# Block-causal attention with one score layout, transposed probabilities and stationary values

## What was changed

Attention now works in pairs of heads (16 of them). Scores are computed once, queries on the partitions; the masked value is -1e9, the maximum goes to ACT as the bias of the exponential, and the same instruction adds up the row sums. The probabilities are transposed by TensorE (14 or 15 transposes of up to 128x128 a head), and copied from PSUM to `probT` by ACT and DVE. The value product holds the value tiles stationary, 64 columns for each head, and streams the transposed probabilities; the two heads' results lie in partitions 0 to 63 and 64 to 127 of one PSUM bank. The output, now with the head dimension on the partitions, is copied to SBUF and transposed back (5 transposes a pair) before it is normalized. Keys and queries come with one load a head into one of four raw buffers, already doubled over the partitions by the host. POOL rounds both (the keys with the scale) and computes the queries' low part, DVE the keys' low part. The cosine and sine tables share memory with the raw buffers and are loaded after the last rounding. Copies of the attention's output into the layout of the MLP are ordered by 9 and 5 DMAs a batch in place of 5 and 9. Added and moved lines, with the old ones left out where the listing above shows them:

```diff
+        prob = sb("prob", [P, 2, PROB_COLS], stack=weights_late)
+        probT = sb("probT", [P, 2, PT_COLS], stack=weights_late)
...
+        row_sum = sb("row_sum", [P, 2, 2 * NT])
...
+        raw = sb("raw", [P, SLOTS, 2, S], stack=operands)
...
+        v_sb = sb("v_sb", [P, 2, NT, P], stack=attention)
+        out_t = sb("out_t", [P, S], stack=attention)
...
+        S_BANK = ((None, 3, 6, 2, 0), (None, 6, 2, 1, 4))
+        SMALL_BANK = 0
+        T_BANK = ((7, 3, 1, 3), (2, 6, 4, 5))
+        V_BANK = (0, 7)
+        OT_BANK = (5, 4)
...
+        def wait_operands(pe, p, h):
+            o = operand(p, h)
+            after(pe, low_keys[h], p)
+            pe.wait_ge(low_queries, 2 * p + h + 1)
+            pe.wait_ge(high_copied[o], 32 * ((2 * p + h) // SLOTS + 1))
...
+        def pe_scores(pe, p, h, t, free):
...
+            wait_operands(pe, p, h)
+            for semaphore, q in free:
+                after(pe, semaphore, q)
+            o = operand(p, h)
+            a = tile_start(t)
+            parts = [(0, S // 2), (S // 2, S)] if t == NT - 1 else [(0, max(width(t), 256))]
             for i, (c, d) in enumerate(parts):
...
+                for q, k in ((q_pair, k_pair), (q_mask, k_mask)):
+                    m = nc.tensor.matmul(psum[S_BANK[h][t] + i][:, 0:d - c], q[:, o, a:a + P], k[:, o, c:d],
                                          start=q is q_pair, stop=q is q_mask)
...
+        def pe_small_scores(pe, p, free):
...
+            for h in range(2):
+                o = operand(p, h)
+                for q, k in ((q_pair, k_pair), (q_mask, k_mask)):
+                    m = nc.tensor.matmul(psum[SMALL_BANK][HD * h:HD * h + HD, 0:HD], q[:, o, 0:HD].bitcast(F32),
+                                         k[:, o, 0:HD].bitcast(F32), start=q is q_pair, stop=q is q_mask)
+            m.then_inc(s_small, 1)
...
+        def dve_max(dve, p, h, t):
...
+            after(dve, s_done[h][t], p)
+            after(dve, exp_done[h][t], p - 2)
+            c = column(h, t)
+            nc.vector.tensor_reduce(neg_max[:, p % 2, c:c + 1], s_cols(h, t), AXY if t == NT - 1 else AX, ALU.max,
+                                    negate=True).then_inc(max_done[h][t], 1)
...
+        def act_exp(act, p, h, t):
...
+            after(act, max_done[h][t], p)
+            after(act, recip_done, p - 2)
+            for g in ({4: 0, 3: 1, 2: 2, 1: 2}[t], 3):
+                after(act, t_done[h][g], p - 1)
+            c = column(h, t)
+            dst, src = prob[:, h, prob_start(t):prob_start(t) + width(t)], s_cols(h, t)
...
+            nc.scalar.activation(dst, src, ACT.Exp, bias=neg_max[:, p % 2, c:c + 1], scale=1.0,
+                                 accum_out=row_sum[:, p % 2, c:c + 1]).then_inc(exp_done[h][t], 1)
...
+        def pe_transposes(pe, p, h, g, free):
...
+            for semaphore, q in free:
+                after(pe, semaphore, q)
+            bank = psum[T_BANK[h][g]]
+            if g == 3:
+                for t in range(1, NT):
+                    a = prob_start(t) + P * t
+                    m = nc.tensor.transpose(bank[0:HD, P * t - P:P * t], prob[:, h, a:a + HD], ident[:, :])
...
+                    for j in range(t):
+                        a = prob_start(t) + P * j
+                        m = nc.tensor.transpose(bank[:, at:at + P], prob[:, h, a:a + P], ident[:, :])
+                        at += P
+                if g == 1 and h:
+                    m = nc.tensor.transpose(bank[0:HD, at:at + P], prob[:, 0, 0:HD], ident[:, :])
+            m.then_inc(t_done[h][g], 1)
...
+        def move(eng, copy, p, h, g):
...
+            after(eng, t_done[h][g], p)
+            after(eng, pv_done[1], p - 1)
+            if g:
+                after(eng, pv_done[0], p - 1)
...
+            bank = psum[T_BANK[h][g]]
+            if g == 0:
+                m = copy(keys_of(h, tile_start(4), 4), bank[:, 0:4 * P].rearrange("p (j r) -> p j r", r=P))
...
+                m = copy(half_keys(h, 0, HD), bank[0:HD, :].rearrange("p (t r) -> p t r", r=P)[:, :, HD:P])
+            m.then_inc(moved[h][g], 1)
...
+        def pe_values(pe, p, half, free):
...
+            for h in range(2):
+                for g in ((1, 2, 3), (0, 1, 3))[half]:
+                    after(pe, moved[h][g], p)
+            for semaphore, q in free:
+                after(pe, semaphore, q)
+            a, b = ((0, SPLIT_COL), (SPLIT_COL, S))[half]
+            last = (2, 4)[half]
+            for j in range(last + 1):
+                q = max(a, P * j)
+                for h in range(2):
+                    m = nc.tensor.matmul(psum[V_BANK[half]][HD * h:HD * h + HD, q - a:b - a],
+                                         v_sb[:, s, j, HD * h:HD * h + HD],
+                                         probT[:, h, PT_STEP * j + q:PT_STEP * j + b], start=j == 0, stop=j == last)
+            m.then_inc(pv_done[half], 1)
...
+        def move_out(eng, copy, p, half):
...
+            after(eng, pv_done[half], p)
+            after(eng, ot_done, p - 1)
+            a, b = ((0, SPLIT_COL), (SPLIT_COL, S))[half]
+            copy(out_t[:, a:b], psum[V_BANK[half]][:, 0:b - a]).then_inc(out_done[half], 1)
...
+        def pe_out_rows(pe, p, free):
...
+            for half in range(2):
+                after(pe, out_done[half], p)
+            for semaphore, q in free:
+                after(pe, semaphore, q)
+            for t in range(1, NT):
+                nc.tensor.transpose(psum[OT_BANK[0]][:, P * t - P:P * t], out_t[:, tile_start(t):tile_start(t) + P],
+                                    ident[:, :])
+            nc.tensor.transpose(psum[OT_BANK[1]][0:HD, 0:P], out_t[:, 0:HD], ident[:, :]).then_inc(ot_done, 1)
...
+        def dve_recip(dve, p):
...
+            nc.vector.tensor_scalar(guarded[:, p % 2, :], row_sum[:, p % 2, :], 1e-9, None, ALU.add
+                                    ).then_inc(guard_done, 1)
+            dve.wait_ge(guard_done, 2 * p + 1)
+            nc.vector.tensor_scalar(guarded[0:HD, p % 2, 1:2], row_sum[HD:P, p % 2, 0:1], 1e-9, None, ALU.add
+                                    ).then_inc(guard_done, 1)
+            dve.wait_ge(guard_done, 2 * p + 2)
+            nc.vector.reciprocal(recip[:, p % 2, :], guarded[:, p % 2, :]).then_inc(recip_done, 1)
...
+        def dve_normalize(dve, p):
...
+            r = recip[:, p % 2, 2:2 * NT].unsqueeze(2).to_broadcast([P, 2 * NT - 2, HD])
+            nc.vector.tensor_tensor(x_raw[:, b % 2, q, 1:NT, :].rearrange("p t (h c) -> p (t h) c", h=2),
+                                    psum[OT_BANK[0]].rearrange("p (n c) -> p n c", c=HD), r, ALU.mult)
...
+        def dve_low_keys(dve, p, h):
...
+            nc.vector.scalar_tensor_tensor(k_pair[0:HD, o, :], raw[0:HD, o, 0, :], SCALE,
+                                           k_pair[0:HD, o, :].bitcast(F32), ALU.mult, ALU.subtract
+                                           ).then_inc(low_keys[h], 1)
@@ -585,14 +667,10 @@
...
-                    for r in (0, HD):
-                        sp.dma_start(k_raw[r:r + HD, h, :], kT[p, h]).then_inc(load_qk[h], 16)
-                        sp.dma_start(q_raw[r:r + HD, h, :], qT[p, h]).then_inc(load_qk[h], 16)
+                    sp.dma_start(raw[:, u % SLOTS, :, :], kq[u // 2, u % 2]).then_inc(load_raw[u % SLOTS], 16)
...
+                    sp.dma_start(v_sb[:, p % 2, :, :], v[p]).then_inc(load_v[p % 2], 16)
...
+                    p, odd = divmod(u - 3, 2)
+                    if p > 1 and odd == 0:
+                        for half in range(2):
+                            after(sp, pv_done[half], p - 2)
+                        load_values(p)
+                    if u and u - 1 + SLOTS < UNITS:
+                        sp.wait_ge(low_queries, u)
+                        sp.wait_ge(low_keys[(u - 1) % 2], (u - 1) // 2 + 1)
+                        load_head(u - 1 + SLOTS)
...
+                for h in range(2):
+                    after(sp, low_keys[h], PAIRS - 1)
+                sp.dma_start(cos_seq[:, :, :], seq_tab[0]).then_inc(tables_in, 16)
+                sp.dma_start(sin_seq[:, :, :], seq_tab[1]).then_inc(tables_in, 16)
...
+                flatten(B - 2)
                 flatten(B - 1)
@@ -693,18 +783,24 @@
...
+                def split(u):
...
+                    pool.wait_ge(load_raw[o], 16 * (u // SLOTS + 1))
+                    if p > 1:
+                        for t in range(1, NT):
+                            after(pool, s_done[h][t], p - 2)
+                        after(pool, s_small, p - 2)
+                    nc.gpsimd.tensor_scalar(k_pair[:, o, :], raw[:, o, 0, :], SCALE, 1.0, ALU.mult, ALU.mult
+                                            ).then_inc(rounded, 1)
+                    nc.gpsimd.tensor_scalar(q_pair[:, o, :], raw[:, o, 1, :], 1.0, 1.0, ALU.mult, ALU.mult
+                                            ).then_inc(rounded, 1)
                     pool.wait_ge(rounded, 2 * u + 2)
```

(203 more changed lines are left out.)

321 lines of the change are left out of this document (107 added, 214 removed).

## The program it belongs to

```python
# q, k, v: (4, 8, 576, 64) float32
scores = scale * q @ k^T                           # per batch and head, 576 x 576
mask   = block_i >= block_j                        # blocks of 64 positions
scores = where(mask, scores, -1e9)
scores = scores - max(scores, axis=-1)
attn   = exp(scores); attn = attn / (sum(attn, axis=-1) + 1e-9)
x      = (attn @ v), heads side by side            # (4, 576, 512)
u = x + real(fft(fft(x, axis=1), axis=2))          # first layer
x = u + relu(layernorm(u) @ w_ch1) @ w_ch2         # 512 -> 2048 -> 512
h = (x^T @ U @ V)^T; u = x + h                     # second layer
out = u + relu(u @ w2_ch1) @ w2_ch2
```

## The kernel as it stood

| | |
|---|---|
| profiled execution, its own time | 1184.84 us |
| its span | 1183.0 us |
| granted TensorE clock | 1.00 throughout |
| TensorE busy | 1162.7 us (98%) |
| busy from 20 to 240 us: PE, PEld, DVE, ACT, POOL | 219.3, 197.1, 117.3, 98.0, 122.7 us |
| rounding of keys or queries, L382 and L383, ACT | 0.67 us each |
| low part of keys or queries, L702 and L706, POOL | 1.42 us each |
| chain that ended last, share on TensorE | 96% |
| first attention matmul, first transform matmul | 14.5 us, 260.2 us |

### One profiled run, no edit

The page is one execution under the profiler, slowest core; times in us unless marked ns, Lnnn a source line. Parts: engine busy times, 40 slices in busy tenths (PEclk is TensorE's granted clock), DMA queues, the critical chain, the costliest instruction groups (busy, mean ns, idle before and its releaser), DMA issues.

```text
span 1183.0 us, 17391 instructions
## 1 busy us (share of the span) xinstructions
PE 1162.7 (98%) x6484; PEld 1022.7 (86%) x6484; DVE 368.6 (31%) x810; ACT 471.0 (40%) x902; POOL 661.8 (56%) x565
## 2 busy tenths in 40 slices
PE   4999999999999999999999999999999999999998
PEld 3888888876689999999999899598999989999997
DVE  2555555533363232322322221432212112121211
ACT  4444444421133443443444343344443444444332
POOL 4337474724356566666567566155556656655664
PEclk9999999999999999999999999999999999999999
DMA  9757575618010000000000043100000000000000
GB/s 220 172 149 190 150 183 144 143 36 274 1 46 1 1 2 1 1 1 1 0 0 0 0 125 125 36 1 1 27 1 27 1 1 27 0 27 0 27 1 27
DMA packets 58557, 64.02 MB, mean 54 GB/s; under 512 B 25777, under 2 KB 34995, under 8 KB 58493
## 3 DMA queue, kind: packets, MB, share of 16 engines
q1 hardware_dynamic: 58392, 62.85, 19.5%
q10 hardware_dynamic: 100, 0.32, 0.1%
HBM read 44.27 MB, written 4.72 MB: 41 GB/s over the span
## 4 chain that ended last, share of the span: by engine, by line
PE 96%; SPq 1%; DMA 1%; DVE 0%; ACT 0%; POOL 0%; issue 0%; POOLq 0%
PE scores_ps L419 34%; PE scores_ps L433 23%; PE bank L433 11%; PE bank L352 9%; PE scores_ps L324 5%; PE scores_ps L254 5%; PE scores_ps L1042 3%; PE scores_ps L448 1%; PE scores_ps L557 1%; PE scores_ps L1061 1%; DMA q_raw<-qT 1%; PE bank L1061 1%; PE scores_ps L1064 1%; SPq L620 0%; DMA batch_sel<-sel_tab 0%; PE bank L557 0%
## 5 line engine op out<-in xcount | busy, mean ns | idle before, releaser
L473 POOL TENSOR_TENSOR w_lo<-w_raw,w_hi 128x512 fp32r<-128x512 f32 x192 | 248.8, 1296 | 266.5 <-ACT w_hi L469 266.5
L504 DVE SCALAR_TENSOR_TENSOR h_lo<-scores_ps,h_hi 128x384 fp32r<-128x384 f32 x192 | 107.0, 557 | 545.3 <-ACT h_hi L500 545.3
L482 POOL TENSOR_TENSOR w_lo<-w_raw,w_hi 128x512 fp32r<-128x512 f32 x192 | 247.5, 1289 | 42.5 <-ACT w_hi L478 41.2
L419 PE MATMUL scores_ps<-inT_hi,w_hi 128*128 128x384 f32 x768 | 260.6, 339 | 0.0
L419 PE MATMUL scores_ps<-inT_hi,w_lo 128*128 128x384 f32 x768 | 258.7, 337 | 0.0
L419 PE MATMUL scores_ps<-inT_lo,w_hi 128*128 128x384 f32 x768 | 257.8, 336 | 0.0
L500 ACT ACTIVATE h_hi<-scores_ps 128x384 fp32r<-128x384 f32 x192 | 94.5, 492 | 265.2 <-PE scores_ps L419 265.2
L478 ACT ACTIVATE w_hi<-w_raw 128x512 fp32r<-128x512 f32 x192 | 121.0, 630 | 155.5 <-PE bank L433 155.5
L433 PE MATMUL scores_ps<-w_hi,h_lo 128*128 128x512 f32 x384 | 152.4, 397 | 0.0
L433 PE MATMUL scores_ps<-w_lo,h_hi 128*128 128x512 f32 x384 | 151.6, 395 | 0.0
L419 PEld LDWEIGHTS scores_ps<-inT_hi,w_hi 128*128 128x128 f32 x768 | 144.3, 188 | 7.2 <-issue 0.2
(11 more groups left out here) (104 smaller groups left out, 1469.5 us busy)
## 6 DMA issues: line engine op xcount, KB each, us to landing
k_raw<-kT SPq DMA_DIRECT2D x64, 144.0 KB, 3.0
q_raw<-qT SPq DMA_DIRECT2D x64, 144.0 KB, 3.0
v_sb<-v_tiles SPq DMA_DIRECT2D x32, 160.0 KB, 3.7
k_mask<-k_pair SPq DMA_DIRECT2D x32, 144.0 KB, 2.9
q_mask<-q_pair SPq DMA_DIRECT2D x32, 144.0 KB, 3.3
w_raw<-w1a SPq DMA_DIRECT2D x16, 256.0 KB, 5.4
w_raw<-w2a SPq DMA_DIRECT2D x16, 256.0 KB, 5.9
w_raw<-w1b SPq DMA_DIRECT2D x16, 256.0 KB, 2.7
```

Source lines behind the costliest of these rows:

```text
L419: m = nc.tensor.matmul(hid_ps[r][:, 0:CN], a[:, r, kd, :], b[:, parity, kd, :], start=kd == 0 and b is inT_hi and a is w1_hi, stop=kd == K ...
L473: nc.gpsimd.tensor_tensor(w1_lo[:, slab % 2, :, :], w1_raw[:, slab, :, :], w1_hi[:, slab % 2, :, :].bitcast(F32), ALU.subtract).then_inc(w ...
L482: nc.gpsimd.tensor_tensor(w2_lo[:, slab % 2, :], w2_raw[:, slab, :], w2_hi[:, slab % 2, :].bitcast(F32), ALU.subtract).then_inc(w2_lo_done, 1)
L504: nc.vector.scalar_tensor_tensor(h_lo[:, slab % 2, :], hid_ps[slab % 2][:, 0:CN], 0.0, h_hi[:, slab % 2, :].bitcast(F32), ALU.max, ALU.sub ...
```

## Forecast, written ahead of the run

TensorE was taken to bound attention: 15.0 us a pair of heads falling to 11.8 (10.5 of work plus 1.3 of waits) saves 51 us over 16 pairs, less 9 for fill and drain, net 42; predicted 1145 us, range 1122 to 1186.

## On the chip

Run time went down by 5.9%.

The changed kernel takes 1114.34 us (median of 4 runs, 1113.72 to 1114.48) against 1184.74 us in the same session: ratio 0.9405, 95% interval 0.9389 to 0.9421, 70.4 us less. The profiled execution took 1114.33 us, its span 1112.4 us. The clock stayed at 1.00.

The account below looks back on a forecast made before the run.

Parts of the forecast that it names:

- That TensorE bounds the stage: Attention, about 15 to 260 us: TensorE busy 98% of the span, with 96% of the chain of waits; other engines have room.
- The overlap, given a chance of 0.7: Value products: two heads' matmuls alternate between halves of the array's columns and overlap, costing 3.2 us a pair; chance 0.7.
- the strongest way to the other side: Column halves don't overlap: 13.7 plus 1.3 us a pair saves nothing, longer fill and drain stay, kernel about 1194 us.
- the serial values at 6.4 us a pair: Value products one after the other: 1,600 columns a head at 2.90 us per 5 x 289 plain float32 columns.
- TensorE's sum of 10.5 us a pair: Attention pair with overlap: scores 2.9, 64-row tiles 0.7, 34 transposes 3.7, values 3.2 us; without overlap 13.7.
- the hand-overs leave it about 1.3 us of waits: Attention pair: other engines near TensorE's time leave it about 1.3 us of waits, making 11.8 us a pair.
- The estimate of engines at 8 to 11 us a pair: Attention: POOL with rounding, ACT and DVE with copies and row sums, each 8 to 11 us a pair, under TensorE.
- The forecast's 11.8: Attention: us for a pair of heads including waits, 3.2 less than 15.0, saving 51 us over 16 pairs.
- filling it and draining it costs about 9 us: Ends of attention's longer pipeline of pairs: filling, then last exps, moves, values and output transposes, with the transform waiting; about 9 us.
- the sum of 1143: Whole kernel: 51 us saved over 16 pairs, about 9 us for fill and drain, net 42 us less; later layers untouched.

## Afterwards

### Why the prediction missed: right mechanism, the handovers and the ends of the pipeline overpriced

The forecast was 1145 us, range 1122 to 1186, faster with 0.78. The measured 1114.3 us is outside the range, on the side of a larger gain: 70.4 us against 39.8.

**Main cause of the gain.** TensorE sets most of the time of attention, and the change brings the time for two heads from 15.0 to 10.73 us, of which 10.35 are TensorE's own work. The larger share comes from the value products. Each of the two heads holds 64 columns stationary, and since their outputs lie in partitions 0 to 63 and 64 to 127, they run at the same time. With both heads' outputs forced into partitions 0 to 63 the values took 5.59 us a pair in place of 2.92 and the kernel 1160.0 us: 45.7 of the 70.4 us are this overlap. With the heads kept in their halves but run one after the other it took 1145.0 us, so the alternation in the program matters as well. The other 24.7 us (1184.7 to 1160.0) are the rest of the rewrite together, one score layout and 60 small value instructions less against 34 transposes more: without overlap a pair still takes 13.6 us in place of 15.0. They were not taken apart. The Trainium skill, "TensorE: Matmul & The Clock Gate", the table in "Why this matters for your kernels", says that matmuls whose outputs start at different 32-partition slices of PSUM run concurrently. An estimate from that page is that the values would halve, and this case's 5.59 against 2.92 us, 1.9 times, agrees.

**That TensorE bounds the stage** held in the main: it kept 96% of the chain of waits, and 10.35 of a pair's 10.73 us are its work. The MLP's 843.0 us did not move.

**The overlap, given a chance of 0.7,** came true; the strongest way to the other side, no overlap and 1194 us, was also mispriced. Without overlap the kernel took 1160.0 us, still faster than before. The forecast had priced the serial values at 6.4 us a pair from a product with 128 stationary columns; they measured 5.59. (It read that product's length, 2.90 us; from start to start, 265.67 to 268.50 us, it is 2.83, which gives 6.3.) It also had 1.3 us of waits a pair and 9 us for the ends, where little was lost.

**TensorE's sum of 10.5 us a pair** came out close, 10.35 us with most of the keys' low part taken off DVE, but in part by luck, since its errors cancel. The values cost 2.92 us and not 3.2, the transposes 3.38 and not 3.7, and the 64-row scores 0.38 and not 0.7: the outputs of the two heads lie in the two halves here too, which was overlooked, and both take as long as one head's did before (0.37, from 242.35 us on). The other scores cost 3.65 us and not 2.9. They were priced at 0.13 us for each 288 columns, but the first score product behind another kind of product takes about 0.24 us to the next start (124.43 to 124.66 us in the timeline after), and the new program changes kind many times in a pair. The kernel before shows the same 0.24 us (254.34 to 254.58).

**The failed step is "the hand-overs leave it about 1.3 us of waits".** The trace shows pairs of 10.33 to 10.92 us and one of 11.28, mean 10.73, so about 0.4. The estimate of engines at 8 to 11 us a pair was fair (DVE 8.7 to 10.6, ACT 7.9, POOL 9.1 to 9.9), but full engines next to TensorE did not mean long waits. The forecast's 11.8 less 10.73 is 1.07 us a pair, 17 us of the miss: about 15 by the waits and 2 by the sum.

What is left of the waits can be traced to one instruction. DVE computes the low part of head 1's next keys once a pair, before it normalizes. In all eight pairs of 10.90 to 10.92 us this instruction takes 1.87 or 1.88 us, in all five of 10.33 to 10.35 us 0.74 to 1.18; the remaining one took 11.28 us and waited 0.7 us for a DMA. Rows of DVE and of TensorE in a long pair:

```profile
118.20 1.88 DVE L462 SCALAR_TENSOR_TENSOR k_pair<-raw,k_pair 64x576 fp32r<-64x576 f32 x1
...
120.61 0.27 DVE L453 TENSOR_TENSOR x_raw<-banks_ps,recip 64x128 f32<-64x128 f32 x1
...
121.47 0.40 DVE L966 COPY probT<-banks_ps 64x256 f32<-64x256 f32 x1
```

```profile
121.03 0.52 PE L349 MATMUL banks_ps<-ident,prob 128*128 128x128 f32 x3
...
122.03 0.36 PE L269 MATMUL banks_ps<-k_pair,q_pair 128*128 128x256 f32 x1
```

TensorE's transposes at 121.03 us need a PSUM bank that DVE's normalization frees at 120.88, and its scores at 122.03 one that DVE's copy frees at 121.87. With this low part computed for 8 of 576 columns, twelve of 14 pairs took about 10.35 us and the kernel 4.0 us less. How thin the margin is, was shown by adding one maximum of 0.73 us a pair to DVE: 11.5 us more. Eight more transposes, 0.87 us a pair on TensorE, cost 9.3 us.

**The second failed step is "filling it and draining it costs about 9 us".** It was taken as an addition to the 15.0 us pairs, without pricing the same ends before. There, attention took 245.7 us for 32 x 7.50 = 240.0, so its ends cost 5.7 us. After, it takes 176.1 us for 16 x 10.73 = 171.7, so they cost 4.4 us. The ends became 1.3 us cheaper, not 9 dearer: 10 us of the miss. The drain is visible in the timeline after, with gaps of 0.6, 0.6 and 1.1 us in front of the last values, the last output transposes and the transform:

```profile
185.26 2.94 PE L400 MATMUL banks_ps<-probT,v_sb 128*64 128x320 f32 x32 [0.56 <-ACT probT L879]
188.80 0.63 PE L421 MATMUL banks_ps<-ident,out_t 128*128 128x128 f32 x4 [0.61 <-DVE out_t L966]
...
190.67 2.69 PE L1132 MATMUL banks_ps<-cos_seq,x_att 64*2 64x289 f32 x10 [1.14 <-DVE x_raw L453]
```

From the first score at 14.6 us to the first values at 25.9 are 11.3 us, 0.6 more than one pair's time, and from the values of the last pair but one to the transform 14.5, 3.8 more. That the ends came out cheaper than before is partly chance: in both kernels TensorE starts at about half its later pace (0.24 us from one 288-column score to the next in place of 0.13), before until 23.5 us, after only until 17.7. By estimate from these times that cost about 4 us before and 1.5 after. The profile's granted clock reads 1.00 there as well, so the cause of the slow start stays open. The transform gave another 1.1 us, and rounding the sum of 1143 up to 1145 the rest.

### What to carry to other kernels

When two small products have 64 stationary columns each, put their outputs into different halves of the PSUM partitions and alternate them in TensorE's program, instruction by instruction; it halved their time here even in float32. Price the start and end of a pipeline in the kernel before as well, and only the difference counts. A full neighbour engine is not a wait yet: read the distance between pairs in the trace, and test the margin by adding one instruction to the neighbour. Price a product in the order in which it will run, as the first of its kind cost about 0.1 us more here.

### What the hardware showed beyond that

**DVE is held up by POOL.** DVE's low part of the keys (two SBUF operands, 64x576) takes 0.74 us at best and up to 1.88 us. The line's durations in the changed kernel, and those of the 8-column form from the run with the short low part (ns, minimum/median/maximum):

```profile
L462 DVE SCALAR_TENSOR_TENSOR k_pair<-raw,k_pair x32: 739/1144/1881, 6.6 to 171.6; 64x576 fp32r<-64x576 f32 x32
```

```profile
L462 DVE SCALAR_TENSOR_TENSOR k_pair<-raw,k_pair x32: 148/614/1337, 6.2 to 168.1; 64x8 fp32r<-64x8 f32 x32
```

An instruction over 8 columns has a median of 614 ns and a minimum of 148, so most of it is standing still. The slow ones meet POOL's tensor_tensor in time. Below are one of the changed kernel and one of the run with 8 columns:

```profile
118.05 1.42 POOL L801 TENSOR_TENSOR q_pair<-raw,q_pair 64x576 fp32r<-64x576 f32 x1
118.20 1.88 DVE L462 SCALAR_TENSOR_TENSOR k_pair<-raw,k_pair 64x576 fp32r<-64x576 f32 x1
```

```profile
116.15 1.41 POOL L801 TENSOR_TENSOR q_pair<-raw,q_pair 64x576 fp32r<-64x576 f32 x1
116.30 1.28 DVE L462 SCALAR_TENSOR_TENSOR k_pair<-raw,k_pair 64x8 fp32r<-64x8 f32 x1
```

The extra time is the same for both widths, 1.88 - 0.74 = 1.14 us and 1.28 - 0.15 = 1.13 us, so it is a wait and not slower work, and the short instruction ends at 117.58 us, within 0.02 us of POOL's at 117.56.

The Trainium skill, "GPSIMD Engine Reference", says in its table of the engine that its SBUF interfaces are shared with VectorE, with contention for DVE instructions that have two SBUF inputs; this trace agrees, with the 1.14 us of wait beside POOL's tensor_tensor. No run here moved POOL's work away, so that POOL is the cause is read from the coincidence and not shown by a run. It also bears on the estimate of margins: DVE's 8.7 to 10.6 us a pair hold a part that is not work.

**A matmul whose output lies in the free half does not wait for its predecessor in the other.** In the run with each value product done for head 0 and then for head 1, 64-row scores of head 0 started at 106.88 us, ahead of value products of head 1 (107.03, 107.20) that come earlier in the program.

**The row sums on ACT are an instruction of their own.** Each exponential with a sum is followed by a read of the accumulator, 203 ns in the mean, 9 a pair and so 1.8 us. ACT had the room, at 7.9 us busy of 10.73. The eight of the large tiles in 14 pairs (30 to 180 us):

```profile
L316 ACT ACTIVATION_READ_ACCUMULATOR prob<-banks_ps,neg_max 128x1 f32 x112 | 22.7, 203 | 0.0
```
